# Gated linear attention and two MLPs: the diagonal term summed with tokens on partitions

## The edit

The ones matmuls, the split in halves, the product with v and the final sum on VectorE are gone. The load of a chunk's values no longer has v with channels on partitions (512 columns); it has r and k with tokens on partitions (2 x 384 columns) beside the values that TensorE uses, so it is 640 KB. GpSimd multiplies r·k·u there, 384 columns wide, VectorE sums each head's 48 channels (`own_sums`, one TENSOR_REDUCE to 128x8), and eight SCALAR_TENSOR_TENSOR of 128x128 add ident times that sum to the masked scores in place (`add_own`), so that the finish gives the whole result in PSUM. The result is read from PSUM: a copy on ScalarE (raw or high half), ahead of that step's gate, and a difference on VectorE (low half). The copy of the transposed keys now stands behind the gate, and the two sums of squares are two stages. Stages move: `suffix` from 0.56 to 0.38, `scores` from 0.56 to 0.38 on TensorE and from 0.75 to 0.56 on VectorE, the check of the result to 4 steps after the finish, `state` and `result_lo` one step earlier. At the start the first values are loaded ahead of u and of the second chunk's rkw.

```diff
+VW = NT + 2 * DM
...
-        vv = [sb(f"vv{n}", [P, 2 * NT]) for n in range(2)]
-        u_col = sb("u_col", [P, NJ, 1])
+        vv = [sb(f"vv{n}", [P, VW]) for n in range(2)]
+        u_all = sb("u_all", [P, NJ + DM])
+        u_col = u_all[:, 0:NJ].rearrange("p (j c) -> p j c", c=1)
+        u_nat = u_all[:, NJ:NJ + DM]
...
-        rk_hi = sb("rk_hi", [P, NT], F32R)
-        rk_lo = sb("rk_lo", [P, NT], F32R)
         a_sb = sb("a_sb", [P, 2, NT])
-        diag_y = sb("diag_y", [P, NT])
-        x_new = sb("x_new", [P, NJ, C])
+        own = sb("own", [P, H])
...
-        ones_bd = sb("ones_bd", [P, P], F32R)
...
             def part_rk(c):
...
-                t = tile_of[c]
-                return x_raw[t.index % 2] if t.raw else x_new[:, :, :]
+                return vv[c % 2][:, NT:NT + DM]
+
+            def wait_v(engine, c):
+                wait(engine, v_loaded[c % 2], (c // 2 + 1) * 16)
+
+            def wait_result(engine, c):
+
+                wait(engine, x_raw_done, min(c + 1, raw_chunks))
+                wait(engine, x_lo_done, c + 1 - raw_chunks)
...
                         wait(sp, y_done, c - 1)
                         wait(sp, u_done, kept(c - 1))
-                        wait(sp, diag_ready, c - 1)
+                        wait(sp, own_done, c - 1)
                         sp.dma_start(vv[c % 2][:, :], v_in[c]).then_inc(v_loaded[c % 2], 16)
...
                     def move_last_pair(c, halves=HEADS):
                         t = tile_of[c]
-                        if t.raw:
-                            wait(sp, x_new_ready, c + 1)
-                        else:
-                            wait(sp, x_hi_done, c + 1 - raw_chunks)
-                            wait(sp, x_lo_done, c + 1 - raw_chunks)
+                        wait_result(sp, c)
...
                         sp.dma_start(rkw[0][:, 2 * NT:RKW], rkw_in[0, :, 2 * NT:RKW]).then_inc(first_w_loaded, 16)
                         sp.dma_start(rkw[0][:, 0:2 * NT], rkw_in[0, :, 0:2 * NT]).then_inc(rkw_loaded[0], 16)
-                        sp.dma_start(u_col[:, :, 0], u_in).then_inc(u_loaded, 16)
+                        sp.dma_start(vv[0][:, :], v_in[0]).then_inc(v_loaded[0], 16)
+                        sp.dma_start(u_all[:, :], u_in).then_inc(u_loaded, 16)
                         sp.dma_start(rkw[1][:, :], rkw_in[1]).then_inc(rkw_loaded[1], 16)
-                        sp.dma_start(vv[0][:, :], v_in[0]).then_inc(v_loaded[0], 16)
                         for n in range(5):
                             load_slot(n)
...
                         b = c % 2
-                        wait_inputs(pool, c)
-                        if tile_of[c].raw:
-                            wait(pool, rk_lo_done, c)
-                        else:
-                            wait(pool, r_dec_done, c + 1)
-                        nc.gpsimd.tensor_tensor(part_rk(c), part_r(b), part_k(b), ALU.mult).then_inc(rk_done, 1)
+                        wait_v(pool, c)
+                        nc.gpsimd.tensor_tensor(part_rk(c), part_rk(c), vv[b][:, NT + DM:VW], ALU.mult).then_inc(rk_done, 1)
                         wait(pool, u_loaded, 16)
                         wait(pool, rk_done, c + 1)
-                        nc.gpsimd.tensor_tensor(pairs(part_rk(c)), pairs(part_rk(c)), u_col[:, :, :].to_broadcast([P, NJ, C]), ALU.mult
-                                                ).then_inc(urk_done, 1)
-
-                    def products_lo(c):
-                        wait(pool, rk_hi_done, c + 1)
-                        wait(pool, dg_done, c)
-                        nc.gpsimd.tensor_tensor(rk_lo[:, :], part_rk(c), rk_hi[:, :].bitcast(F32), ALU.subtract
-                                                ).then_inc(rk_lo_done, 1)
+                        nc.gpsimd.tensor_tensor(part_rk(c), part_rk(c), u_nat, ALU.mult).then_inc(urk_done, 1)
                     def add_range(c):
...
-                        wait(pool, x_new_ready, c + 1)
-                        if tile_of[c].raw:
-                            wait(pool, x_moved, 32 * (c + 1))
+                        wait(pool, x_moved, 32 * (c + 1))
                         pool.wait_ge(cleared, 2)
                         wait(pool, x_checked, c)
-                        nc.gpsimd.tensor_tensor(x_sum[:, :, :], x_sum[:, :, :], x_result(c), ALU.add
-                                                ).then_inc(x_checked, 1)
+                        t = tile_of[c]
+                        if t.raw:
+                            x = x_raw[t.index % 2]
+                        else:
+                            x = x_hl[t.index % 2][:, :, 0, in_tile(c)].bitcast(F32)
+                        nc.gpsimd.tensor_tensor(x_sum[:, :, :], x_sum[:, :, :], x, ALU.add).then_inc(x_checked, 1)
                     due = by_step(("products", lambda c: FINISH[c - 1], range(2, CHUNKS)),
-                                  ("products_lo", lambda c: FINISH[c - 1] + 1, range(1, CHUNKS)),
-                                  ("check", lambda c: FINISH[c] + (5 if c < RAW_TILES else 2), range(0, CHUNKS)),
+                                  ("check", lambda c: FINISH[c] + 4, range(0, CHUNKS)),
                                   ("range", lambda c: FINISH[c - 1] + 2, range(1, CHUNKS)),
                                   ("keys", lambda c: between(c - 1, 0.6), range(2, CHUNKS)))
...
                                              ACT.Copy).then_inc(load_hi_done, 1)
...
                         wait(act, range_added, c)
                         wait(act, suffix_done, c + 1)
                         nc.scalar.activation(squares[:, :], suffix[:, 1:1 + SCAN], ACT.Square,
                                              accum_out=range_new[:, 0:1]).then_inc(range_taken, 1)
...
+                        wait(act, range_added, c)
...
                                              accum_out=range_new[:, 1:2]).then_inc(range_taken, 1)
-                    def products_hi(c):
-                        wait(act, urk_done, c + 1)
-                        wait(act, dg_done, c)
-                        nc.scalar.activation(rk_hi[:, :], part_rk(c), ACT.Copy).then_inc(rk_hi_done, 1)
...
-                        nc.scalar.activation(x_hl[t.index % 2][:, :, 0, in_tile(c)], x_new[:, :, :], ACT.Copy
-                                             ).then_inc(x_hi_done, 1)
+                            if t.index > 1:
+                                wait(act, x_checked, tiles[t.index - 1].first)
+                        wait(act, y_done, c + 1)
+                        if t.raw:
+                            nc.scalar.activation(x_raw[t.index % 2], pairs(y_bank[:, :]), ACT.Copy).then_inc(x_raw_done, 1)
+                        else:
+                            nc.scalar.activation(x_hl[t.index % 2][:, :, 0, in_tile(c)], pairs(y_bank[:, :]), ACT.Copy
+                                                 ).then_inc(x_hi_done, 1)
                     def high_part(s, t, f):
...
                             nc.scalar.activation(act_r[:, f % 2, :], h, ACT.Sigmoid, scale=1.702).then_inc(sigmoid_done, 1)
-                    due = by_step(("result_hi", lambda c: FINISH[c] + 1, range(raw_chunks, CHUNKS)),
-                                  ("products_hi", lambda c: FINISH[c - 1] + 1, range(1, CHUNKS)),
-                                  ("range", lambda c: FINISH[c - 1] + 1, range(1, CHUNKS)),
-                                  ("natural", lambda c: between(c, 0.19) + 1, [c for c in range(1, CHUNKS) if keeps(c)]))
+                    due = by_step(("result_hi", lambda c: FINISH[c] + 1, range(1, CHUNKS)),
+                                  ("natural", lambda c: between(c, 0.19), [c for c in range(1, CHUNKS) if keeps(c)]),
+                                  ("suffix_range", lambda c: max(FINISH[c - 1], 0), range(1, CHUNKS)),
...
                     act.wait_ge(biases, 2) if chunked else None
                     if chunked:
-                        act.wait_ge(blocks, 3)
-                        nc.scalar.activation(ones_bd[:, :], diag_y[:, 0:P], ACT.Copy).then_inc(ones_made, 1)
-                        take_range(0)
+                        suffix_range(0)
+                        prod_range(0)
                         natural_keys(0)
-                        products_hi(0)
-                        wait(act, x_new_ready, 1)
+                        result_hi(0)
+                        wait(act, x_raw_done, 1)
                         rows = HEADS[1]
                         act.dma_start(x_raw[0][rows.start + D:rows.stop, 0:KC, :],
...
                                 read_acc(tiles[t.index - 1])
                             if chunked:
                                 for stage, c in due.get(s, ()):
-                                    if stage == "natural":
-                                        natural_keys(c)
+                                    if stage == "result_hi":
+                                        result_hi(c)
                             gate(s, t, f)
```

(148 more changed lines are left out.)

25 lines of the change are left out of this document (9 added, 16 removed).

## What the kernel has to compute

```python
# r, k, v, w: (4 batches, 8 heads, 768 tokens, 48); u: (8, 48); w lies in 0.8 to 0.95
for t in range(S):
    kt, vt, rt, wt = (k[:, :, t], v[:, :, t], r[:, :, t], w[:, :, t])
    cur = np.einsum('bhd,bhe->bhde', u[None] * kt, vt)
    y[:, :, t] = np.einsum('bhd,bhde->bhe', rt, state + cur)
    state = wt[:, :, :, None] * state + np.einsum('bhd,bhe->bhde', kt, vt)
# then, on the 3072 tokens of 384 channels, two MLPs with d_ff = 2048:
h = x @ w_in                               # 384 -> 2048
g = np.where(h >= 1, h, np.where(h <= -1, 0.0, (h + 1) ** 2 / 4))
x = g @ w_out                              # 2048 -> 384
h = x @ w_in2
out = (h / (1 + np.exp(-1.702 * h))) @ w_out2
```

## The kernel as it stood

| | |
|---|---|
| time, median of 3 runs (lowest to highest) | 959.69 us (959.15 to 959.87) |
| the profiled execution: its time, its span | 958.98 us, 954.6 us |
| TensorE busy | 930.2 us (97% of the span), granted clock full throughout |
| VectorE, ScalarE, GpSimd busy | 519.3, 455.6, 199.5 us |
| VectorE busy from 66 to 112 us | 38.35 of 46 us; TensorE 43.62 |
| TensorE busy from 157 to 560 us | 403 of 403 us |
| the chain that ended last, by engine | TensorE 94% |
| the ones matmuls (L913, L914): share of the chain | 1.1% and 0.6% |
| mask of the scores (L727), product with v (L719), sum of the result (L737), VectorE | 682, 681, 688 ns each |
| split of the diagonal product: ScalarE L581, GpSimd L484 | 616, 1343 ns each |
| smallest VectorE work, RECIPROCAL of 128x4 (L697) | 181 ns |
| loads from HBM: rkw, vv of one chunk | 770.5 KB, 512.0 KB |

### Its profile

How to read it: one execution, slowest core, us unless ns; L and a number is a source line. 1 busy time by engine, 2 the same in 40 slices (tenths; PEclk the granted TensorE clock), 3 DMA queues, 4 the chain that set the end, 5 groups by cost and what they waited for, 6 DMA issues and landing times.

```text
span 954.6 us, 17206 instructions
## 1 busy us (share of the span) xinstructions
PE 930.2 (97%) x6530; PEld 906.0 (95%) x6530; DVE 519.3 (54%) x848; ACT 455.6 (48%) x945; POOL 199.5 (21%) x173
## 2 busy tenths in 40 slices
PE   5999999999999999999999999999999999999996
PEld 4899899999999999999999999999999999999996
DVE  5577868676566665676536763434334343434332
ACT  2666565654555556555457743333343333333332
POOL 5346534333233333332201310000000000000000
PEclk9999999999999999999999999999999999999999
DMA  6722232222211322321005420101010101010000
GB/s 235 288 69 92 64 92 81 95 87 73 85 61 60 93 74 71 105 68 53 5 5 165 124 77 1 50 1 50 1 50 1 51 1 50 1 50 1 25 1 28
DMA packets 37720, 61.69 MB, mean 65 GB/s; under 512 B 3136, under 2 KB 26368, under 8 KB 37632
## 3 DMA queue, kind: packets, MB, share of 16 engines
q1 hardware_dynamic: 37568, 60.51, 19.8%
q10 hardware_dynamic: 64, 0.02, 0.0%
HBM read 48.82 MB, written 9.44 MB: 61 GB/s over the span
## 4 chain that ended last, share of the span: by engine, by line
PE 94%; ACT 2%; DVE 1%; issue 1%; POOL 1%; DMA 1%; SPq 0%; DVEq 0%; ACTq 0%; POOLq 0%
PE acc L1001 40%; PE hid L976 40%; PE att L948 3%; PE att L927 3%; PE att L942 2%; PE hid L971 2%; PE acc L997 2%; PE att L913 1%; PE att L958 1%; PE att L906 1%; PE att L914 1%; DMA rkw<-in_rkw 0%; DVE g_lo L799 0%; ACT act_c L619 0%; ACT w_hi L559 0%
## 5 line engine op out<-in xcount | busy, mean ns | idle before, releaser
L976 PE MATMUL hid<-x_r,w_hi 128*128 128x384 f32 (+1 forms) x1536 | 377.1, 328 | 0.2 <-DVE act_r L789 0.2
L976 PEld LDWEIGHTS hid<-x_r,w_hi 128*128 128x128 f32 x1536 | 272.5, 188 | 0.5 <-issue 0.5
L1001 PE MATMUL acc<-g_hi,w_hi 128*128 128x384 f32 (+1 forms) x768 | 255.4, 333 | 2.5 <-DVE g_lo L799 2.5
L1001 PE MATMUL acc<-g_lo,w_hi 128*128 128x384 f32 (+1 forms) x768 | 251.9, 328 | 0.0
L1001 PE MATMUL acc<-g_hi,w_raw_r 128*128 128x384 f32 (+1 forms) x768 | 251.9, 328 | 0.0
L976 PE MATMUL hid<-x_r,w_raw_r 128*128 128x384 f32 (+1 forms) x768 | 251.8, 328 | 0.0
L799 DVE TENSOR_TENSOR g_lo<-act_r,g_hi 128x384 fp32r<-128x384 f32 (+1 forms) x256 | 165.7, 647 | 90.2 <-ACT g_hi L602 89.8
L602 ACT ACTIVATE g_hi<-act_r 128x384 fp32r<-128x384 f32 (+1 forms) x256 | 130.5, 510 | 139.4 <-DVE act_r L793 73.0
L793 DVE TENSOR_TENSOR act_r<-hid,act_r 128x384 f32<-128x384 f32 x128 | 71.4, 558 | 163.7 <-ACT act_r L624 163.6
L619 ACT ACTIVATE act_c<-hid,one_half 128x384 f32<-128x384 f32 (+2 forms) x160 | 82.1, 513 | 147.3 <-PE hid L976 120.2
L1001 PEld LDWEIGHTS acc<-g_hi,w_hi 128*128 128x128 f32 x768 | 144.4, 188 | 5.8 <-DVE g_lo L799 3.3
(11 more groups left out here) (84 smaller groups left out, 734.7 us busy)
## 6 DMA issues: line engine op xcount, KB each, us to landing
rkw<-in_rkw SPq DMA_DIRECT2D x23, 770.5 KB, 4.4
vv<-in_v SPq DMA_DIRECT2D x24, 512.0 KB, 4.0
w_raw<-in_weights SPq DMA_DIRECT2D x32, 384.0 KB, 4.2
x_scratch<-acc_out SPq DMA_DIRECT2D x24, 192.0 KB, 2.5
rkw<-x_scratch SPq DMA_DIRECT2D x24, 192.0 KB, 3.5
out<-acc_out SPq DMA_DIRECT2D x7, 576.0 KB, 3.3
x_r<-x_r SPq DMA_DIRECT2D x44, 48.0 KB, 2.2
out<-acc_out SPq DMA_DIRECT2D x3, 192.0 KB, 2.3
```

The costliest lines, as they stand in the source:

```text
L976: last = nc.tensor.matmul(h, w, x[:, kc, part, 0:t.width], start=kc == 0 and n == 0, stop=kc == KC - 1 and n == 2)
L1001: last = nc.tensor.matmul(acc, w, g[:, f % WR, 0:t.width], start=f == 0 and n == 0, stop=f == FS - 1 and n == 2)
```

## Timing with the edit

Run time went up by 0.54%.

The changed kernel takes 964.23 us (median of 7 runs, 962.28 to 966.28), the kernel before on the same chip 959.28 us (7 runs, 958.35 to 959.87): ratio 1.0054, 95% interval 1.0042 to 1.0065. It is slower by about 5 us where 7 us less was forecast. The profiled execution has a span of 962.3 us against 954.6 before, so the records of the engines show 7.7 us more and not 5. That the part outside the records shrank by about 2.5 us is measured; what it is, no trace here shows. So effects read from finishes and spans are set against the 7.7 us, and effects read from times against the 5 us.

A forecast was written before the change was run, and what follows sets the result against it. The prediction took TensorE to bound the kernel, busy 403 of 403 us between 157 and 560 us. It summed 959.7 - 11 + 0.5 + 3 + 0.5 = 952.7 us and predicted 952.5 us, range 946.5 to 957.5.

The forecast's parts named there:

- The matmuls saved: TensorE, two ones matmuls gone per chunk: 0.45 to 0.66 us saved each, 10.4 to 15.2 over 23 chunks, 11 taken.
- The opening: Start of the kernel: first finish again at about 14 us, little gained; 0 to +1 us, +0.5 in the sum.
- The early suffix: Chunk 2's suffix, moved from VectorE's step 4 to 2 ahead of the gate, waits for its rkw: +3 us.
- VectorE's work: Per chunk VectorE gains about 0.7 us, eight adds at 0.2 us included; GpSimd loses 1.34 us; counted +0.5 us.
- The strongest way to slower: Eight adds at 0.4 us each hold VectorE's gates 0.5 us every chunk, giving back 12 us: 962 us; slower 0.07.
- the forecast's other terms: Terms besides VectorE's work: matmuls saved -11 us, opening +0.5 us, early suffix of chunk 2 +3 us.

## Looking back

### Why the prediction was wrong: the adds were priced as if VectorE had its memory alone

The main cause: each chunk got eight small VectorE adds with both tensor inputs in SBUF (ident and the masked scores), and while GpSimd works such an add is held, up to 1.94 us instead of 0.34. At chunks 3 and 4, where GpSimd splits weights, a group of eight took 6.5 to 6.7 us instead of 2.2, held the gate of the MLP step behind it, and TensorE idled 4.0 to 4.6 us each time. With the adds reading the scores from PSUM, same number and same place (the diagonal term is then left out of the output), the longest took 0.348 us and the kernel 950.6 us instead of 964.2: 13.6 us, more than twice the 5 us by which the change was slower than before.

**The matmuls saved: right, at the low end.** Taking away the two ones matmuls was to save 0.45 to 0.66 us a chunk. It saved 0.48: the finishes of chunks 8 to 23 gained 7.19 us over 15 chunks. The forecast that 0.2 us would be inherited by the group behind the scores held (1.76 us there, against 1.56 for other groups). By the Trainium skill ("TensorEngine Tiling (Array Packing)", Key Properties) a change of tiling mode drains TensorE. The scores and the state update use half-array tiles, the projections don't, and the 0.2 us behind both agree with it; behind the transposes of the keys, fp32 on the full array, a group took 1.57 us. At 0.48 us for each of 23 chunks about 11 us were gained, as reckoned.

**The opening: right.** The first finish was to begin at about 14 us again, and began at 14.26 us (14.08 before).

**The early suffix: right in kind, too small, and with a part missed.** Moving chunk 2's suffix (a scan on VectorE over its decays) two steps forward was to make VectorE's gate wait for the load of its rkw and cost 3 us. With that stage alone put back the kernel took 960.7 us, 3.5 us less. But the finish of chunk 1 was 6.1 us late, and two things were not in the 3 us. The idle time of 3.45 us was followed by 5 us at 1.2 GHz in which six matmuls took 1.28 us instead of 0.67; the prediction priced idle time alone. And VectorE also waited 3.67 us for the inputs of the new head sums, which come with the vv load; the second vv landed only at about 25.5 us, and no step of the prediction asked for that. In the changed kernel this wait is hidden, as the rkw landed later still; with the suffix put back it showed as 1.35 us of idle TensorE. The rkw was later too (the vv load is larger; that this is the reason wasn't tested): the scan started at 29.97 us instead of 28.60, and TensorE idled another 1.23 us behind it and the mask. The finish of chunk 1 was still 2.6 us late.

**VectorE's work: the step that failed.** Eight adds were to take 0.2 us each, and the whole of VectorE's change was counted with 0.5 us. The holding of the adds cost 13.6 to 13.9 us (13.9 with the suffix of chunk 2 put back in both kernels compared). Unheld they took 0.27 us each (2.15 to 2.18 us for eight), a small miss. Held by GpSimd they took up to 0.84 us on average in a group, and the waits of TensorE behind them brought half clock too (0.50 from 75 to 80 us). The price came from a row of a single small instruction, and GpSimd was put down as a relief, since it lost 1.34 us of work a chunk, and not as a partner in a conflict. The trace before had the sign. Two scans of the same size with two inputs in SBUF, at 78.8 us beside a split of GpSimd and at 63.5 us with GpSimd idle, took 2.06 and 1.22 us. The mask of the scores, which has one of its inputs in PSUM, kept its 0.68 us beside a split. And a product of 128x256 in the state update, both inputs in SBUF, met GpSimd in all of its 16 places before and in none after the change (one line of before, one of after, from the view of the line: shortest, median and longest in ns):

```profile
L760 DVE TENSOR_TENSOR state<-state_sum,suffix x16: 1061/1086/1482, 39.5 to 466.2; 128x256 f32<-128x256 f32 x16
L744 DVE TENSOR_TENSOR state<-state_sum,suffix x16: 424/425/427, 43.1 to 469.0; 128x256 f32<-128x256 f32 x16
```

The Trainium skill ("SBUF — State Buffer", SBUF: two separate sides) has a VectorE instruction with two SBUF inputs and a GpSimd one that reads SBUF take a shared pair of ports as an exclusive lock for a whole instruction. The traces agree: longest add 1.94 us, the splits of GpSimd 1.8 to 2.6 us, no add above 0.348 us once one input was in PSUM.

**What was told apart.** That the adds were too much work is refuted: with seven of eight adds left out the kernel took 947.6 us, only 3.0 us less than with all eight reading the scores from PSUM; and with GpSimd's eight weight splits moved onto VectorE, which gave it more work in the same stretch, the kernel took 955.6 us, 8.7 us less than the changed kernel. That writing in place was the cause is refuted too: with the adds writing elsewhere but still reading two SBUF tensors the kernel took 964.5 us. The strongest way to slower that the prediction named, adds of 0.4 us that hold the gates, was near in its time, 962 us; with the forecast's other terms kept, its 12 us would even have given 964. That nearness is luck, as it put the loss in every chunk, at 0.5 us each. The loss lay ahead of the finishes of chunks 3 and 4, where weight splits and adds meet, and behind chunk 8 the longer adds cost nothing.

**The sum.** By the spans of the profiled executions, one of each kernel, the change cost 7.7 us. The matmuls gave 11.0. With the early suffix put back the span was 3.7 us shorter, and with the adds reading PSUM as well another 13.3 us shorter. That leaves 1.7 us, lost ahead of the finish of chunk 6 and not taken apart further. By device time the change cost only 5 us, since the time outside the engines' records became about 2.5 us shorter; nothing in the prediction foresaw this and no run shows its cause, so without this luck the miss would have been larger. With both losses taken away (suffix of chunk 2 put back, adds reading PSUM, diagonal term left out) the kernel took 946.8 us, 12.3 us under the kernel before and 17.4 under the changed one.

### What to carry to other kernels

Before small instructions are added to VectorE, look what GpSimd does in the same steps and how many of their tensor inputs lie in SBUF. Here an add cost its unheld time where one input was in PSUM, and up to the time of the GpSimd instruction beside it where both were in SBUF. Many short instructions fared worse than one long one, as each can be caught anew: eight adds grew by 4.5 us, a scan by 0.8 to 1.0 us. A way to keep the diagonal term and yet read the scores from PSUM wasn't tried; with the whole output, giving GpSimd's weight splits to VectorE was what helped. A stage moved forward must be checked against the landing time of everything it reads, the transfers that the change itself makes new inputs among them, and a wait of TensorE as long as those of 3.45 to 4.56 us here is to be priced with a possible stretch at half clock behind it.

### What the runs showed of the hardware

- An unheld VectorE add of 128x128 fp32 has a record of 0.343 us (median), but eight in a row take 2.15 to 2.18 us, so 0.27 us each.
- A VectorE product of 128x256 fp32 with both inputs in SBUF took 0.42 us with GpSimd idle and 1.06 to 1.10 us beside GpSimd's work (15 of 16 records before; the other 1.48 us).
- Idle times of TensorE of nearly the same length did not always cost the clock: after 3.45 us idle the granted clock was 0.50 from 31 to 36 us, after 3.42 us in the variant with adds reading PSUM the same stretch was at 1.00. After 4.56 us idle it was 0.50 from 75 to 80 us. The Trainium skill ("TensorE: Matmul & The Clock Gate", HAM oscillation — how this bites in real kernels) tells of TensorE falling to half rate after waits between bursts of matmuls; the waits of 3.45 and 4.56 us agree with it, and behind the one of 3.42 us the trace shows no fall.
- The changed kernel spreads wider: 962.3 to 966.3 us in 7 runs, against 958.4 to 959.9 before. Its longer runs have the lower mean granted clock (0.991 at 962.3 us, 0.986 at 966.3 us).
